# 15 instead of 13 leading pairs of the first MLP, and a new order of the last loads of the keys' image, in a kernel of attention and two MLPs

**Profiler page.** How to read it: one execution, slowest core, us unless ns; L and a number is a source line. 1 busy time by engine, 2 the same in 40 slices (tenths; PEclk the granted TensorE clock), 3 DMA queues, 4 the chain that set the end, 5 groups by cost and what they waited for, 6 DMA issues and landing times.

```text
span 1315.7 us, 17880 instructions
## 1 busy us (share of the span) xinstructions
PE 1288.9 (98%) x5844; PEld 1069.7 (81%) x5844; DVE 1227.6 (93%) x1165; ACT 1141.1 (87%) x1315; POOL 438.5 (33%) x201
## 2 busy tenths in 40 slices
PE   7899999999999999999999999999999999999998
PEld 6687888888888888888888888888888888878886
DVE  5799999999999999999999999999999999999888
ACT  2777989989889889898898898988988989889997
POOL 1655325145053251450532514505325145052000
PEclk9999999999999999999999999999999999999999
DMA  9111230311202202112022021120220210201000
GB/s 335 19 25 41 57 65 1 65 43 23 64 15 49 64 0 64 46 18 64 15 49 64 0 64 45 19 64 13 51 64 0 64 39 18 57 12 45 8 9 16
DMA packets 118356, 58.23 MB, mean 44 GB/s; under 512 B 103088, under 2 KB 104240, under 8 KB 118064
## 3 DMA queue, kind: packets, MB, share of 16 engines
q1 hardware_dynamic: 117264, 57.64, 18.9%
q10 hardware_dynamic: 1056, 0.13, 0.1%
HBM read 16.84 MB, written 6.29 MB: 18 GB/s over the span
## 4 chain that ended last, share of the span: by engine, by line
PE 44%; DVE 25%; ACT 16%; issue 13%; SPq 1%; DMA 1%; POOL 1%; ACTq 0%; DVEq 0%
PE ps L896 18%; PE ps L872 18%; DVE g_lo L661 11%; DVE gate L655 7%; ACT g_hi L488 5%; PE ps L763 5%; DVE turned_p L585 3%; ACT gate L474 3%; ACT pt_hi L430 3%; ACT probs L424 3%; DVE out_sb L668 1%; DVE x_lo L590 1%; SPq L280 1%; PE ps L816 1%; PE ps L808 1%
## 5 line engine op out<-in xcount | busy, mean ns | idle before, releaser
L661 DVE TENSOR_TENSOR g_lo<-gate,g_hi 128x1024 fp32r<-128x1024 f32 x384 | 557.0, 1451 | 8.4 <-ACT g_hi L488 8.4
L655 DVE SCALAR_TENSOR_TENSOR gate<-gate,ps 128x1024 f32<-128x1024 f32 x384 | 463.5, 1207 | 13.7 <-ACT gate L482 10.9
L488 ACT ACTIVATE g_hi<-gate 128x1024 fp32r<-128x1024 f32 x384 | 403.0, 1049 | 1.5 <-DVE gate L655 1.4
L348 POOL TENSOR_TENSOR pt_lo<-pt,pt_hi 128x1024 fp32r<-128x1024 f32 x66 | 179.2, 2716 | 534.7 <-ACT pt_hi L430 534.7
L896 PE MATMUL ps<-g_hi,w_hi 128*128 128x512 f32 x768 | 302.1, 393 | 5.8 <-DVE out_sb L668 3.9
L896 PE MATMUL ps<-g_hi,w_lo 128*128 128x512 f32 x768 | 299.8, 390 | 0.0
L896 PE MATMUL ps<-g_lo,w_hi 128*128 128x512 f32 x768 | 299.6, 390 | 0.0
L472 ACT ACTIVATE gate<-ps 128x1024 f32<-128x1024 f32 x192 | 196.3, 1023 | 66.4 <-PE ps L872 66.2
L474 ACT ACTIVATE gate<-ps 128x1024 f32<-128x1024 f32 x192 | 196.7, 1025 | 52.7 <-PE ps L872 52.6
L343 POOL TENSOR_TENSOR probs<-probs,rinv 128x768 f32<-128x768 f32 x96 | 204.5, 2140 | 70.8 <-DVE rinv L579 70.7
L482 ACT ACTIVATE gate<-gate 128x1024 f32<-128x1024 f32 x188 | 199.6, 1062 | 6.0
(11 more groups left out here) (75 smaller groups left out, 1407.8 us busy)
## 6 DMA issues: line engine op xcount, KB each, us to landing
pt<-turned_p SPq DMA_DIRECT2D x352, 96.0 KB, 2.1
kv_sb<-in_kv SPq DMA_DIRECT2D x12, 512.0 KB, 8.5
out<-out_sb SPq DMA_DIRECT2D x94, 64.0 KB, 1.8
q_in<-in_q SPq DMA_DIRECT2D x88, 64.0 KB, 2.2
w_raw<-in_moe_w_in SPq DMA_DIRECT2D x2, 1024.0 KB, 15.6
out_sb<-in_q SPq DMA_DIRECT2D x1, 256.0 KB, 10.0
q_in<-in_q SPq DMA_DIRECT2D x1, 256.0 KB, 14.1
out<-out_sb ACTq DMA_DIRECT2D x2, 64.0 KB, 2.4
```

The lines of the kernel that those rows point to most:

```text
L348: nc.gpsimd.tensor_tensor(piece(pt_lo, g), piece(pt, g), piece(pt_hi, g).bitcast(F32), ALU.subtract).then_inc(pt_lo_done, 1)
L488: nc.scalar.activation(g_hi[:, n % RING, :], gate[:, n % RING, :], ACT.Copy).then_inc(g_hi_done, 1)
L655: nc.vector.scalar_tensor_tensor(out=gate[:, n % RING, :], in0=gate[:, n % RING, :], scalar=6.0 if mlp == 1 else 1.0, in1=hidden, op0=ALU. ...
L661: nc.vector.tensor_tensor(g_lo[:, n % RING, :], gate[:, n % RING, :], g_hi[:, n % RING, :].bitcast(F32), ALU.subtract).then_inc(g_lo_done, 1)
```

**Timings so far.**

| quantity | value |
|---|---|
| time, median of 3 runs | 1317.85 us (1317.23 to 1320.11) |
| profiled execution: its time | 1317.43 us |
| profiled execution: its span | 1315.7 us |
| PE busy | 1288.9 us, 98% of the span |
| DVE busy | 1227.6 us, 93% |
| ACT busy | 1141.1 us, 87% |
| POOL busy | 438.5 us, 33% |
| PE busy from 0 to 25 us | 16.89 of 25 us |
| PE busy from 25 to 100 us | 68.21 of 75 us |
| PE busy from 200 to 1200 us | 996.58 of 1000 us |

**Computes.**

```python
def attn(q, kv, w_sr):                      # q (1, 12288, 128), kv (1, 384, 32, 128)
    kv_pool = kv.reshape(B, H // 4, 4, W // 4, 4, C).mean(axis=(2, 4))
    k = v = kv_pool.reshape(B, -1, C) @ w_sr            # 768 keys
    s = (q @ k.transpose(0, 2, 1)) / sqrt(C)
    a = exp(s - s.max(-1)); a /= a.sum(-1) + 1e-9
    return a @ v
def moe(x, w_in, w_out):                    # w_in (128, 2048), w_out (2048, 128)
    h = x @ w_in
    return (h * clip(h + 3, 0, 6) / 6) @ w_out
def moe2(x, w_in, w_out):
    h = x @ w_in                            # beta = 1
    return where(h >= 1, h, where(h <= -1, 0, (h + 1) ** 2 / 4)) @ w_out
out = moe2(moe(attn(q, kv, w_sr)), ...)
```

**Patch.** ALONE goes from PAIRS + 5 to PAIRS + 7, that is from 13 to 15 pairs, and the tables of steps are renumbered. The keys' image is loaded in 13 parts instead of 12, the last two of them half as large; the first tile of q is loaded behind all of them and not behind the eighth, `w_sr` as before behind the fourth. TensorE leaves out `keep_warm` after the last two parts and multiplies the keys of an image third right behind its last part; ScalarE and VectorE take q's split at other places. The hand-written order of weights, softmax and gates of tiles 1 to 3 is changed in places, and `take_results` becomes the first thing in VectorE's step.

```diff
--- before.py
+++ after.py
@@ -31,7 +31,6 @@
     FB = F // P
     PAIRS = FB // 2
     KVROWS = HH // P
-    KVPARTS = 4
     KJ = KEYS // KVROWS
     BJ = KJ // P
     assert C == P and N % TOK == 0 and HH % P == 0 and KHALF <= BANK and PAIRS == 8 and KB == 6 and TILES % 2 == 0
@@ -39,7 +38,7 @@
 
     LEAD = 2
 
-    ALONE = PAIRS + 5
+    ALONE = PAIRS + 7
     blocks = [(t, p) for t in range(TILES) for p in range(PAIRS)]
     slots = [(1, *b) for b in blocks[:ALONE]]
     for ahead, b in zip(blocks[ALONE:], blocks):
@@ -84,28 +83,28 @@
     PIECES = 3
     scored = [(a, r) for a in range(4, TILES) for r in range(SUB)]
     scores_at = {slot(a - LEAD, 0) + (1, 3, 5, 7)[r]: (a, r) for a, r in scored}
-    turn_at = {slot(a - LEAD, 4) + (3, 4, 6, 7)[r]: (a, r) for a, r in scored}
+    turn_at = {slot(a - LEAD, 4) + (1, 5, 6, 8)[r]: (a, r) for a, r in scored}
     pieces = [(a, g) for a in range(3, TILES) for g in range(PIECES)]
-    piece_at = {slot(a - 1, 0) + (7, 9, 10)[g]: (a, g) for a, g in pieces}
+    piece_at = {slot(a - 1, 0) + (7, 9, 11)[g]: (a, g) for a, g in pieces}
     values_at = {slot(a - 1, 0) + (9, 11, 13)[g]: (a, g) for a, g in pieces}
     x_at = {slot(a - 1, 0) + 14: a for a in range(3, TILES)}
-    turn_q_at = {slot(a - LEAD - 1, 0) + 3: a for a in range(5, TILES)}
-    high_q_at = {slot(a - LEAD - 1, 0) + 15: a for a in range(5, TILES)}
+    turn_q_at = {slot(a - LEAD - 1, 0) + 6: a for a in range(5, TILES)}
+    high_q_at = {slot(a - LEAD - 1, 0) + 14: a for a in range(5, TILES)}
 
     scores_at |= {n: (2, r) for r, n in enumerate((4, 5, 7, 8))}
-    scores_at |= {n: (3, r) for r, n in enumerate((9, 10, 12, 13))}
+    scores_at |= {n: (3, r) for r, n in enumerate((9, 10, 11, 12))}
     exp_at = {n + 1: ar for n, ar in scores_at.items()}
     turn_at |= {n: (2, r) for r, n in enumerate((6, 7, 9, 10))}
-    turn_at |= {n: (3, r) for r, n in enumerate((14, 16, 19, 20))}
+    turn_at |= {n: (3, r) for r, n in enumerate((13, 15, 17, 18))}
     BATCHED = 4
     invert_at = {n: ar for n, ar in exp_at.items() if ar[0] < BATCHED}
     invert_at |= {slot(a - LEAD, 0) + 8: (a, SUB - 1) for a in range(BATCHED, TILES)}
-    piece_at |= {n: (2, g) for g, n in enumerate((14, 15, 16))}
-    values_at |= {n: (2, g) for g, n in enumerate((16, 17, 18))}
-    x_at |= {6: 1, 18: 2}
-    turn_q_at |= {4: 3, 14: 4}
+    piece_at |= {n: (2, g) for g, n in enumerate((12, 13, 15))}
+    values_at |= {n: (2, g) for g, n in enumerate((14, 15, 16))}
+    x_at |= {6: 1, 16: 2}
+    turn_q_at |= {4: 3, 15: 4}
     high_q_at |= {8: 3, 17: 4}
-    first_values_at = {5: 1}
+    first_values_at = {4: 1}
     score_step = {ar: n for n, ar in scores_at.items()}
     value_step = {ag: n for n, ag in values_at.items()}
     W_PIECE = 1024
@@ -139,6 +138,10 @@
         WCOLS = 4 * F
         KVW = WW * C
         WG = WW // POOL
+
+        parts = [(j, g, 2) for j in range(KVROWS) for g in range(0, WG, 2)]
+        parts[-1:] = [(KVROWS - 1, WG - 2, 1), (KVROWS - 1, WG - 1, 1)]
+        PARTS = len(parts)
         w_hi = sb("w_hi", [P, WCOLS], F32R)
 
         with ExitStack() as first:
@@ -182,7 +185,7 @@
 
         wsr_in = sem("wsr_in")
         w_in = [sem(f"w_in{i}") for i in range(4)]
-        kv_in = [sem(f"kv_in{i}") for i in range(KVPARTS * KVROWS)]
+        kv_in = [sem(f"kv_in{i}") for i in range(PARTS)]
         const_step, const_done = sem("const_step"), sem("const_done")
         halves_summed, cols_summed, cols_used, pooled_copied = (
             sem("halves_summed"), sem("cols_summed"), sem("cols_used"), sem("pooled_copied"))
@@ -288,15 +291,12 @@
                         "o i g j -> (o i) g j")
                     sp.dma_start(target, block_rows(out_sb, b)).then_inc(stored, 16)
 
-            for j in range(KVROWS):
-                for h in range(KVPARTS):
-                    part = slice(h * (KVW // KVPARTS), (h + 1) * (KVW // KVPARTS))
-                    sp.dma_start(kv_sb[:, j * KVW:(j + 1) * KVW][:, part],
-                                 kv_rows[j, :, part]).then_inc(kv_in[KVPARTS * j + h], 16)
-                if j == 0:
+            for m, (j, g, count) in enumerate(parts):
+                part = slice(g * POOL * C, (g + count) * POOL * C)
+                sp.dma_start(kv_sb[:, j * KVW:(j + 1) * KVW][:, part], kv_rows[j, :, part]).then_inc(kv_in[m], 16)
+                if m == 3:
                     sp.dma_start(w_sr_sb[:], w_sr).then_inc(wsr_in, 16)
-                if j == 1:
-                    load_first_q(0)
+            load_first_q(0)
             sp.dma_start(w_raw[:, IN1:IN1 + F], w_in1).then_inc(w_in[0], 16)
             load_first_q(1)
             sp.dma_start(w_raw[:, OUT1:OUT1 + F].rearrange("p (f c) -> p f c", c=C),
@@ -364,14 +364,14 @@
             normalise(0, 2, 0)
             normalise(0, 3, 0)
             weights_low(1)
+            normalise(1, 0, 0)
             weights_low(2)
-            normalise(1, 0, 0)
             normalise(1, 1, 0)
             normalise(1, 2, 0)
             normalise(1, 3, 0)
             weights_low(3)
+            weights_low(4)
             q_low(2, 0)
-            weights_low(4)
             weights_low(5)
             weights_low(6)
             normalise(2, 0, 0)
@@ -386,8 +386,8 @@
             normalise(3, 2, 0)
             probs_low(2, 2, 0)
             q_low(4, 0)
+            weights_low(7)
             normalise(3, 3, 0)
-            weights_low(7)
 
             def period(t, k):
                 for r in range(SUB):
@@ -453,14 +453,14 @@
                 keys = slice(j * KJ, (j + 1) * KJ)
                 act.wait_ge(cols_used, j + 1)
                 nc.scalar.activation(pooled_t[:, keys], pooled_keys(j), ACT.Copy).then_inc(pooled_copied, 1)
+                if j == KVROWS - 1:
+                    q_high(0, 0)
                 act.wait_ge(kt_done, j + 1)
                 for b in range(BJ * j, BJ * (j + 1)):
                     nc.scalar.activation(by_quadrant(kt_hi, b), raw_block(b), ACT.Copy,
                                          scale=SCALE).then_inc(kt_hi_done, 1)
                 act.wait_ge(v_done, j + 1)
                 nc.scalar.activation(v_hi[:, keys], raw_values(j), ACT.Copy).then_inc(v_hi_done, 1)
-                if j == 1:
-                    q_high(0, 0)
 
             def gate_input(n, k):
                 mlp = slots[n][0]
@@ -524,28 +524,28 @@
             first_high(0, 2)
             first_high(0, 3)
             weights_high(1)
-            weights_high(2)
             q_high(1, 0)
             x_high(0, 0)
+            weights_high(2)
             softmax_exp(1, 0, 0)
             softmax_exp(1, 1, 0)
+            weights_high(3)
             softmax_exp(1, 2, 0)
-            q_high(2, 0)
             gate_input(0, 0)
             softmax_exp(1, 3, 0)
-            weights_high(3)
+            q_high(2, 0)
             gate_input(1, 0)
+            first_high(1, 0)
             gate_high(0, 0)
-            first_high(1, 0)
             first_high(1, 1)
+            gate_input(2, 0)
+            weights_high(4)
+            first_high(1, 2)
+            first_high(1, 3)
             gate_high(1, 0)
-            weights_high(4)
-            gate_input(2, 0)
-            first_high(1, 2)
             gate_input(3, 0)
-            first_high(1, 3)
+            gate_high(2, 0)
             weights_high(5)
-            gate_high(2, 0)
 
             mlps(act, step)
             act.wait_ge(out_ready, TILES)
@@ -590,19 +590,20 @@
                 nc.vector.tensor_tensor(x_lo[:, a % 2, :], ps[:, x_bank(a), :], x_hi[:, a % 2, :].bitcast(F32),
                                         ALU.subtract).then_inc(x_lo_done, 1)
 
-            PART = KVW // KVPARTS
-            PG = WG // KVPARTS
+            def image(m):
+                j, g, count = parts[m]
+                return kv_sb[:, j * KVW + g * POOL * C:j * KVW + (g + count) * POOL * C]
 
             def sum_halves(m):
-                part = kv_sb[:, m * PART:(m + 1) * PART].rearrange("p (g b c) -> p g b c", b=2, c=2 * C)
+                part = image(m).rearrange("p (g b c) -> p g b c", b=2, c=2 * C)
                 dve.wait_ge(kv_in[m], 16)
                 nc.vector.tensor_tensor(part[:, :, 0], part[:, :, 0], part[:, :, 1], ALU.add).then_inc(halves_summed, 1)
 
             def sum_cols(m):
-                j, h = m // KVPARTS, m % KVPARTS
-                part = kv_sb[:, m * PART:(m + 1) * PART].rearrange("p (g b c) -> p g b c", b=POOL, c=C)
+                j, g, count = parts[m]
+                part = image(m).rearrange("p (g b c) -> p g b c", b=POOL, c=C)
                 dve.wait_ge(halves_summed, m + 1)
-                nc.vector.tensor_tensor(col_sum[:, j, h * PG:(h + 1) * PG, :], part[:, :, 0], part[:, :, 1],
+                nc.vector.tensor_tensor(col_sum[:, j, g:g + count, :], part[:, :, 0], part[:, :, 1],
                                         ALU.add).then_inc(cols_summed, 1)
 
             def keys_low(j):
@@ -624,19 +625,21 @@
```

(55 more changed lines are left out.)

**Outcome.** Run time went down by 0.52%.

The changed kernel takes 1311.0 us (1310.96 to 1311.63, 5 runs) beside 1318.33 us for the kernel before on the same chip (1317.23 to 1320.11, 5 runs): a ratio of 0.9948, 95% interval 0.9937 to 0.9958. That is 0.52% faster. One of the 13 executions of the kernel before beside the first four experiments took 4493.76 us; it is slow, and every comparison is made without it.

What follows compares the result with a forecast made beforehand. It took TensorE as busy without real gaps from about 130 us, with unchanged matmuls, so only its idle time could move: 1317.85 - 2.5 - 1.5 + 3.5 - 2 = 1315.4 us, between 1311 and 1320.

Steps and rivals of the forecast that it cites:

- order of tile 1: Tile 1: normalisation ahead of a weight split, and VectorE's turn of q out of the row maxima, may give 1.5 us.
- where tile 2 comes in: Tile 2's probabilities are asked for in step 12 instead of 14, before their transfers end: a loss of 3 to 4 us.
- The loop's term: In the loop, TensorE waits 20 times for results to be taken, 3.9 us in all; some 2 us of it go.
- The reason given for the loop: Taking of results comes first in VectorE's step, no longer behind x's split, saving some 2 us.
- the stand: At tile 2, ScalarE waits for turned probabilities and TensorE behind it; the 1.8 us wait becomes about 5.
- the way to a slower kernel: Waiting at tile 2 lowers TensorE's clock, crowded VectorE steps cost a few tenths per tile: 1321 us; chance of slower 0.17.
- The start's term: At the image's end, half parts, no keep_warm behind them and q loaded last bring tile 0's scores forward about 2.5 us.

Runs made afterwards that it cites:

- the first four experiments: Kernel before: taking results ahead of x's split, 1317.57 us; loop's new steps alone, 1311.73. Changed kernel: taking behind gate product, 1339.5; fewer idle transposes at image's end, 1312.35.

**Why the prediction was right, and where its steps were not.**

The prediction gave 1315.4 us, in a range of 1311 to 1320, and faster as the likeliest outcome. The kernel came out faster, at 1311.0 us, the lower edge of that range. Its signs were right; the sizes of its terms for the loop and for tile 2, and its reason for the loop, were not. That the sum still fell into the range is in part luck: it forecast 2.5 us and 7.3 were measured, because the loop won five times its term. By the landmarks on VectorE, with 5.44 us allowed for two pairs of the second MLP:

| part | predicted | measured |
|---|---|---|
| first scores | -2.5 us | -0.7 |
| order of tile 1 | -1.5 | -1.5 |
| where tile 2 comes in | +3.5 | +5.9 |
| the loop, 19 tiles | -2 | -10.4 |
| the end | not named | +0.8 |
| sum | -2.5 | -5.9 |

The measured column compares one profiled execution of each kernel, with spans 6.0 us apart. Its first and third rows depend on which execution of the kernel before is taken; this is told below.

**The main cause.** The gain is the loop's: a tile of 512 queries takes 52.13 us instead of 52.67. The largest part that one edit gives alone is the placing of the four turns, that is block transpositions, of probabilities (steps 1, 5, 6, 8 behind the tile's middle instead of 3, 4, 6, 7). With these four numbers alone the kernel before takes 1311.48 us for 1318.05, a ratio of 0.9954 (0.9937 to 0.9970) beside 0.9948 for the whole change. The mechanism, by the timelines: VectorE's split of a gate (its low part, a difference) reads two tiles in SBUF, and when it is issued while GpSimd works it ends 1.08 us after that GpSimd instruction has ended, wherever it started. Between 200 and 1200 us the kernel before has 95 such splits, recorded with 1.35 to 3.27 us, and all of them do so; a split that meets no GpSimd instruction takes 1.17 to 1.23 us. Before, the longest split of a tile was issued 0.23 us into a GpSimd instruction and was 3.25 us long; now a turn of 0.90 us runs in that time, and the split behind it, of 2.42 us, ends as soon after GpSimd as before. Not all of these 0.8 us are kept, because the turns' other places make another split longer (2.29 us for 1.41) and one shorter (1.35 for 1.89). In sum VectorE reaches the taking of results 0.31 us earlier in each tile (23.62 us after the row maximum for 23.93), and TensorE's gap at the next output sum falls by the same 0.31 us (0.62 to 0.31).

In the Trainium skill, "SBUF — State Buffer", section "Who interferes with whom", says that "a DVE instruction with two SBUF inputs contends with a GpSimd instruction that reads SBUF", and that one with at most one SBUF input outside the two-port modes does not. This trace agrees: the split with two inputs from SBUF takes 1.2 us alone and up to 3.27 us beside GpSimd, while the turn (one input) takes 0.96 to 0.98 us and the gate product (its other input in PSUM) 1.21 us in either case.

**The loop's term was mis-sized by the row it was read from.** The prediction took the matmul rows, 20 waits of 0.2 us or 3.9 us in all, and called TensorE free of gaps worth the name. The weight loads of the same product wait 12.5 us in the same run, 0.6 each, and a further 0.28 us a tile stands before the next hidden product. A matmul is drawn 0.39 us long although its successor starts after 0.227, so part of each gap is drawn as busy. The loop had 0.90 us of gaps a tile, not 0.2.

**The reason given for the loop was wrong.** The prediction held that the taking of results would gain because it no longer stood behind x's split of 0.60 us. With that one swap in the kernel before, the time is 1317.57 us, ratio 1.0002 (0.9993 to 1.0012). The gaps only move, from 0.62 + 0.28 us to 0.43 + 0.46. VectorE comes late there by the sum of its work, and its order in one step does not change the sum. In the changed kernel the swap has no effect in any step: with 15 leading pairs the taking falls in step 2 of a tile and x's split in step 14, which never meet. The order does count if something is put ahead that was not ahead: with the gate product ahead of the taking, a tile took 53.27 us and the kernel 1339.5 us.

**What the 15 pairs did.** The whole loop gain is 0.54 us a tile; the new steps of turns, pieces and q alone, with 13 pairs, give 0.31 (52.36 us). By elimination the other 0.23 us belongs to the 15 pairs, which move the taking from step 14 to step 2: there the only gap of a tile is 0.24 us. This was not run alone and is argued, not shown.

The 15 pairs also have a price, where tile 2 comes in. The prediction named its mechanism rightly, and the stand too, about 5 us: tile 2's pieces are asked for two steps sooner, while its transfers end only as much sooner as the start was shortened (the first piece is taken at 103.75 us for 105.85). ScalarE waits 7.15 us, VectorE 6.25 and TensorE 4.89 us. What failed is that the prediction let this wait stand in place of the old one of 1.8 us for x. It came on top: the wait for x is still there with 1.50 us, and a wait of 0.9 us for a gate product follows. The matmul rows give 4.89 + 1.50 + 0.9 = 7.3 us of waits in this stretch, where the kernel before had 1.8 for x and 0.6 for a softmax, 2.4 us together. That is 4.9 us more; the term was 3.5.

The prediction also named, as the way to a slower kernel, that the stand lowers TensorE's clock. It did: with a granted clock of a half for most of them, the twelve matmuls behind the stand took 4.6 us for the 2.8 that twelve take after a wait at full clock, a loss of 1.8 us. The profiled kernel before lost nearly as much (4.4 us, a loss of 1.6) after its wait for x, and so of the 5.9 us of the table 4.9 are waits, 0.2 the clock, and 0.8 were not traced. But four other kernels with 13 leading pairs had that wait with 1.80 to 1.84 us and no fall of the clock. Beside one of them, whose only edit was the swap, the stretch cost 7.2 us: 4.9 of waits, 1.8 of clock, and 0.5 that was not traced.

The net of 15 pairs, hand-written order and image together is small: 1311.0 us against 1311.48 with the turns alone, 7.3 us and 6.6 us below their own runs of the kernel before, and the intervals of the two ratios overlap.

**The start's term was neither confirmed nor refuted in size.** The prediction gave 2.5 us for half parts, no idle transposes behind them, and q loaded last. The pair of profiled executions shows 0.7 us. But the start of the kernel before varies: its first scores begin at 26.93 to 29.09 us in five executions, those of the changed start at 26.24 and 26.00 us, which is 0.7 to 3.1 us and 1.7 by the medians. What the runs do show is what the term left out. At 21.24 us all sums are done, while two sets of idle transposes still stand in TensorE's program ahead of the last pooling (23.34 us). With three such sets removed as well, the poolings run without a gap and the first scores come another 1.1 us sooner, but the kernel takes 1312.35 us, no better: behind its stand of 5.50 us at tile 2 the granted clock stayed at half for longer, and twelve matmuls took 5.3 us instead of 4.6.

**Two theories formed after the result fell too.** One was the swap above. The other was that the third piece, taken one step later, made the gain. Alone, it makes the kernel slower: 1323.11 us, ratio 1.0043 (1.0026 to 1.0060), with 24.20 us from the row maximum to the taking of results instead of 23.93. These 0.27 us are one split of VectorE that met its GpSimd instruction earlier and took 1.67 us for 1.41. In the run with all new steps, where the turns lie elsewhere, it did no such harm. What a step costs depends on when the split beside it meets a GpSimd instruction.

**What to carry to other kernels.**

Look for a kernel's small periodic gaps in the weight-load rows and in the period between two landmarks, not in the matmul rows or the busy share of the whole span, which stayed at 98% while each tile became 0.54 us shorter. Where VectorE and GpSimd run side by side, place VectorE's instructions with one SBUF input at the moments when a two-input one would have to sit out a GpSimd instruction, and add up all splits of the period afterwards: here one became 0.8 us shorter and the period 0.3. Swapping neighbours on a late engine only moves the gap (0.90 us a tile before, 0.89 after); what counts is how long the engine takes up to that point. Before the start of a kernel is judged by a landmark, look how far that landmark moves between executions with the same start: here 2.2 us.

**What the hardware showed that was not expected.**

- VectorE's time up to the taking of results and TensorE's gap go together within a few hundredths over four kernels that differ in the loop's steps: 23.93 us and 0.62 us, 24.20 and 0.89 us, 23.62 and 0.31 us with the turns alone, and the same 0.31 us with all new steps.
- VectorE's split is recorded as busy while it waits for GpSimd (3.25 us for 1.2 us of work), so VectorE's 93% holds hidden waiting.
- A later third piece opened a gap of 1.20 us in GpSimd's work, and made the kernel 0.43% slower: one split of each tile met its GpSimd instruction 1.83 us after the start of it instead of 3.07, and took 1.67 us for 1.41.
- After the same stand of TensorE of 1.80 to 1.84 us the granted clock fell to a half in one profiled execution out of five, and cost 1.6 us there. After a stand of 4.9 to 5.5 us it fell in all three executions with 15 leading pairs; the first twelve matmuls took 4.4, 4.6 and 5.3 us instead of 2.8.
